# Attention and a gated expert layer on one core: where the softmax constant is added, who splits the first weights, and how the handover is ordered

### What is the reference?

```python
scores = np.matmul(q, k.transpose(0, 1, 3, 2)) / np.sqrt(D)
scores = np.where(block_i >= block_j, scores, -1000000000.0)   # blocks of 64
attn = np.exp(scores - np.max(scores, axis=-1, keepdims=True))
attn = attn / (np.sum(attn, axis=-1, keepdims=True) + 1e-09)
x = np.matmul(attn, v)             # reshaped to 2304 tokens x 512

p = domain_probs / (domain_probs.sum(-1, keepdims=True) + 1e-09)
for e in range(4):                 # w1: 4 x 512 x 1024, w2: 4 x 1024 x 512
    h = np.maximum(x @ w1[e], 0.0)
    out += p[:, e:e + 1] * (h @ w2[e])
```

### What was edited?

Five things are done. The sum and the constant 1e-9 stand beside each other in `prob_sum`, and `add_eps` is a reduction over pairs instead of an addition of a constant. GpSimd makes both parts of the first expert weights at the end of turn 15 (ScalarE and VectorE did them before), and the loads of these weights are issued three pairs before the end of the loads and not behind them. The first half of stage 0 has bank 1 of its own, so that the second no longer waits for the first to be read out. In the last turn several pieces stand in another order: the products of stage 0 between the transposes and the products with V, the second weights' split later, GpSimd's `scale_tail` ahead of `widen_inverse`. TensorE does 22 transposes of the identity at the start and not 28.

```diff
--- before.py
+++ after.py
@@ -15,6 +15,7 @@
 BLOCK = 64
 BANK = 512
 MASKED = -float(2 ** 30)
+EPS = 1e-9
 
 
 def block_attention_moe(nc, qk, v, gates, w1, w2, out):
@@ -67,7 +68,8 @@
         gate_sum, top = place("gate_sum", [P, N // P], F32, top)
         gate_inv, top = place("gate_inv", [P, N // P], F32, top)
         neg_max, top = place("neg_max", [P, CHUNKS, 2], F32, top)
-        prob_sum, top = place("prob_sum", [P, CHUNKS, 2], F32, top)
+
+        prob_sum, top = place("prob_sum", [P, CHUNKS, 2, 2], F32, top)
         sum_eps, top = place("sum_eps", [P, CHUNKS, 2], F32, top)
         inv_sum, top = place("inv_sum", [P, CHUNKS, 2], F32, top)
         inv_wide, top = place("inv_wide", [P, FULL, 2, D], F32, top)
@@ -160,6 +162,8 @@
         INV_BANK = 7
         LAST = 2
         UP_BANK = 3
+
+        FIRST_UP_BANK = 1
 
         PRODUCTS = ((1, A11, B11), (2, A12, B21), (7, S3, T3), (4, A22, T4), (5, S1, T1), (6, S2, T2), (3, S4, B22))
         FIRST_PART = 4
@@ -288,6 +292,9 @@
 
             return min(max(s - STAGES, 0), STAGES * (BLOCKS - 2))
 
+        def up_bank(s, g):
+            return FIRST_UP_BANK if s == 0 and g == 0 else UP_BANK
+
         def place_in(p):
             return [n for n, _, _ in PRODUCTS].index(p) + 1
 
@@ -382,15 +389,16 @@
                 if p + 1 < PAIRS:
                     load_qk(p + 1)
                 load_v(p)
+                if p == PAIRS - 3:
+                    load_w1(0)
+                    load_w1(1)
+                    load_w2(0)
                 if p == 3:
                     sp.wait_ge(gate_step, GATE_STEPS)
                     sp.dma_start(gates_d.rearrange("e (p t) -> p e t", p=P), gate_own[:, :, :]).then_inc(gates_kept, 16)
                 if p == 4:
                     sp.wait_ge(gates_kept, 16)
                     load_gates(0)
-            load_w1(0)
-            load_w1(1)
-            load_w2(0)
             for s in range(STEPS):
                 b, i = s // STAGES, s % STAGES
                 if s > 0:
@@ -414,7 +422,8 @@
             pool.wait_ge(zeroed, 1)
             nc.gpsimd.affine_select(out=ident[:, :], in_=ident[:, :], compare_op=ALU.not_equal, fill=1.0,
                                     base=0, pattern=[[-1, P]], channel_multiplier=1).then_inc(ident_ready, 1)
-            nc.gpsimd.memset(prob_sum[:, FULL, :], 1.0)
+            nc.gpsimd.memset(prob_sum[:, :, :, 1], EPS)
+            nc.gpsimd.memset(prob_sum[:, FULL, 1, 0:1], 1.0)
             nc.gpsimd.memset(probs[FULL][:, :, :], 0.0).then_inc(zeroed, 1)
 
             def split_qk(p):
@@ -464,21 +473,34 @@
                 nc.gpsimd.tensor_tensor(x_lo[:, x_cols(p)], x_sum[:, p % 2, :], x_hi[:, x_cols(p)].bitcast(F32),
                                         ALU.subtract).then_inc(x_ready, 1)
 
+            def split_first_w1():
+                pool.wait_ge(w1_loaded[0], 16)
+                nc.gpsimd.tensor_scalar(w1_hi[0][:, :, :], w1_raw[0][:, :, :], 1.0, 1.0, ALU.mult,
+                                        ALU.mult).then_inc(w1_hi_done, 1)
+                pool.wait_ge(w1_hi_done, 1)
+                nc.gpsimd.tensor_tensor(w1_lo[0][:, :, :], w1_raw[0][:, :, :], w1_hi[0][:, :, :].bitcast(F32),
+                                        ALU.subtract).then_inc(w1_ready, 1)
+
             def clear_zeros(r):
                 if r == 1:
                     pool.wait_ge(x_done[LAST], PAIRS)
                 nc.gpsimd.memset(w2_hi[r][:, ZERO, :].bitcast(F32), 0.0).then_inc(zeros_ready, 1)
 
             for t in range(PAIRS + 1):
+                if 0 < t < PAIRS:
+                    widen_inverse(t - 1)
                 if t > 0:
+                    scale_tail(t - 1)
+                if t == PAIRS:
                     widen_inverse(t - 1)
-                    scale_tail(t - 1)
                 if t > 2:
                     x_lo_of(t - 3)
                 if t + 1 < PAIRS:
                     split_qk(t + 1)
                 if t < PAIRS:
                     split_v(t)
+                if t == PAIRS - 1:
+                    split_first_w1()
             for p in (PAIRS - 2, PAIRS - 1):
                 x_lo_of(p)
             for r in range(2):
@@ -499,7 +521,7 @@
                     if c == FULL:
                         dst = dst.rearrange("p (a b) -> p a b", a=2)
                     nc.scalar.activation(dst, scores_of(p, c, h), ACT.Exp, bias=neg_max[:, c, h:h + 1],
-                                         accum_out=prob_sum[:, c, h:h + 1]).then_inc(exp_done, 1)
+                                         accum_out=prob_sum[:, c, h, 0:1]).then_inc(exp_done, 1)
 
             def transposed_hi(p, c, n):
                 act.wait_ge(t_filled[n], CHUNKS * p + c + 1)
@@ -575,8 +597,6 @@
                 now, before = t < PAIRS, t > 0
                 if now:
                     exp(t, 0)
-                else:
-                    w1_hi_of(1)
                 if before:
                     transposed_hi(t - 1, 3, 0)
                 if now:
@@ -587,14 +607,18 @@
                     x_hi_of(t - 3)
                 if now:
                     exp(t, 1, (1,))
-                if before:
+                if before and now:
                     transposed_hi(t - 1, 4, 0)
                     transposed_hi(t - 1, 4, 1)
+                if before:
                     move_output(0, t - 1, 0)
                 if now:
                     exp(t, 2)
                 if before:
                     move_output(0, t - 1, 1)
+                if not now:
+                    transposed_hi(t - 1, 4, 0)
+                    transposed_hi(t - 1, 4, 1)
                 if now:
                     transposed_hi(t, 0, 0)
                     transposed_hi(t, 0, 1)
@@ -603,6 +627,7 @@
                     transposed_hi(t, 1, 1)
                 else:
                     w2_hi_of(0)
+                    w1_hi_of(1)
                 if before:
                     move_output(1, t - 1, 0)
                 if now:
@@ -614,11 +639,9 @@
                     move_output(2, t - 1, 1)
                 if now:
                     transposed_hi(t, 2, 1)
-                if t == PAIRS - 1:
-                    w1_hi_of(0)
-            x_hi_of(PAIRS - 2)
             sums_hi_of(0)
             h_hi_of(0, 1)
+            x_hi_of(PAIRS - 2)
             x_hi_of(PAIRS - 1)
 
             for s in range(STEPS):
@@ -653,7 +676,7 @@
 
             def add_eps(p):
                 dve.wait_ge(exp_done, EXPS * (p + 1))
-                nc.vector.tensor_scalar_add(sum_eps[:, :, :], prob_sum[:, :, :], 1e-9).then_inc(eps_added, 1)
+                nc.vector.reduce_sum(sum_eps[:, :, :], prob_sum[:, :, :, :], AX.X).then_inc(eps_added, 1)
 
             def inverse(p):
                 dve.wait_ge(eps_added, p + 1)
@@ -730,7 +753,7 @@
                     dve.wait_ge(gate_step, e - 1)
                     nc.vector.tensor_tensor(gate_sum[:, :], gate_sum[:, :], gate_raw[:, e, :], ALU.add).then_inc(gate_step, 1)
                 dve.wait_ge(gate_step, E - 1)
-                nc.vector.tensor_scalar_add(gate_sum[:, :], gate_sum[:, :], 1e-9).then_inc(gate_step, 1)
+                nc.vector.tensor_scalar_add(gate_sum[:, :], gate_sum[:, :], EPS).then_inc(gate_step, 1)
                 dve.wait_ge(gate_step, E)
                 nc.vector.reciprocal(gate_inv[:, :], gate_sum[:, :]).then_inc(gate_step, 1)
                 dve.wait_ge(gate_step, E + 1)
@@ -754,7 +777,7 @@
                 else:
                     dst = h_sum[r][:, A12:A22 + 1, 0:half]
                 dve.wait_ge(up_done, 2 * s + g + 1)
-                nc.vector.scalar_tensor_tensor(dst, banks[:, UP_BANK, 0:size].rearrange("p (n t) -> p n t", n=2), 0.0,
+                nc.vector.scalar_tensor_tensor(dst, banks[:, up_bank(s, g), 0:size].rearrange("p (n t) -> p n t", n=2), 0.0,
                                                gate[b % 2][:, e, 0:size].rearrange("p (n t) -> p n t", n=2),
                                                ALU.max, ALU.mult).then_inc(h_out, 1)
 
@@ -832,8 +855,6 @@
                     transposed_lo(t - 1, 2, 1)
                 if now:
                     row_max(t, 1)
-                else:
-                    w1_lo_of(1)
                 if earlier:
                     add_output(2, t - 2, 1)
                 if before:
@@ -857,6 +878,9 @@
                     transposed_lo(t, 0, 0)
                 if before:
                     add_output(0, t - 1, 1)
+                if not now:
+                    transposed_lo(t - 1, 4, 0)
+                    transposed_lo(t - 1, 4, 1)
                 if now:
                     transposed_lo(t, 0, 1)
                     row_max(t, 4)
@@ -872,8 +896,7 @@
                     transposed_lo(t, 2, 0)
                 if t == 0:
                     own_gates()
-                if t == PAIRS - 1:
-                    w1_lo_of(0)
+            w1_lo_of(1)
             hidden(0, 1)
             add_output(2, PAIRS - 1, 1)
             scale_output(PAIRS - 1)
@@ -997,7 +1020,7 @@
```

(27 more changed lines are left out.)

### What does the profiler show before the change?

One profiled execution on the slowest core, in us unless ns is written; L12 is line 12 of the kernel. 1 busy time (PEld: TensorE's weight loads), 2 busy tenths in 40 slices (PEclk: granted clock), 3 DMA queues, 4 the chain that ended last, 5 costly groups with the idle time before them and its releaser, 6 DMA issues.

```text
span 1001.0 us, 15760 instructions
## 1 busy us (share of the span) xinstructions
PE 970.4 (97%) x6060; PEld 848.8 (85%) x6060; DVE 723.7 (72%) x1188; ACT 492.4 (49%) x930; POOL 161.5 (16%) x199
## 2 busy tenths in 40 slices
PE   6999999979999999999999999999999999999997
PEld 5878888867888888899999899999989999998886
DVE  5899999967767766676666766666676666677664
ACT  4899999954434334334343344343334343343443
POOL 7488888720000000000000000000000000000000
PEclk9999999999999999999999999999999999999999
DMA  3242222317556557866666666566567566556553
GB/s 103 79 120 78 77 78 77 116 43 252 178 193 218 170 193 237 284 192 219 181 211 208 211 236 220 179 211 207 188 218 239 179 211 208 189 190 199 181 179 117
DMA packets 71003, 176.75 MB, mean 177 GB/s; under 512 B 27024, under 2 KB 27536, under 8 KB 70928
## 3 DMA queue, kind: packets, MB, share of 16 engines
q1 hardware_dynamic: 70928, 175.73, 54.9%
HBM read 154.18 MB, written 21.53 MB: 176 GB/s over the span
## 4 chain that ended last, share of the span: by engine, by line
PE 79%; ACT 8%; DVE 8%; issue 4%; DMA 1%; POOL 0%; DVEq 0%; ACTq 0%; POOLq 0%
PE banks L1000 38%; PE banks L1135 24%; PE banks L1100 12%; ACT probs L501 5%; DVE pT_lo L668 2%; ACT x_moved L512 2%; PE banks L960 2%; ACT pT_hi L507 1%; DVE neg_max L648 1%; PE banks L981 1%; DMA w_raw<-w 1%; DVE sum_eps L656 1%; PE banks L941 1%; DVE x_sum L686 1%; DVE h_lo L788 1%
## 5 line engine op out<-in xcount | busy, mean ns | idle before, releaser
L548 ACT CAST h_hi<-h_sum 128x512 fp32r<-128x512 f32 (+2 forms) x208 | 132.5, 637 | 299.6 <-DVE h_sum L757 194.1
L1000 PE MATMUL banks<-x_lo,w_hi 128*128 128x512 f32 (+1 forms) x640 | 238.1, 372 | 10.3 <-DVE h_sum L757 6.9
L1000 PE MATMUL banks<-x_hi,w_lo 128*128 128x512 f32 (+1 forms) x640 | 236.7, 370 | 0.0
L1000 PE MATMUL banks<-x_hi,w_hi 128*128 128x512 f32 (+1 forms) x640 | 235.6, 368 | 0.0
L757 DVE SCALAR_TENSOR_TENSOR h_sum<-banks,gate 128x512 f32<-128x512 f32 (+1 forms) x160 | 102.0, 637 | 165.3 <-PE banks L1000 164.9
L1135 PE MATMUL banks<-w_hi,h_lo 128*128 128x256 f32 (+1 forms) x672 | 192.2, 286 | 0.3 <-DVE w_lo L704 0.3
L1135 PE MATMUL banks<-w_hi,h_hi 128*128 128x256 f32 x672 | 190.1, 283 | 0.0
L1135 PE MATMUL banks<-w_lo,h_hi 128*128 128x256 f32 x672 | 190.1, 283 | 0.0
L788 DVE TENSOR_TENSOR h_lo<-h_sum,h_hi 128x512 fp32r<-128x512 f32 (+2 forms) x208 | 140.6, 714 | 35.9 <-ACT h_hi L548 30.5
L1000 PEld LDWEIGHTS banks<-x_lo,w_hi 128*128 128x128 f32 x640 | 120.8, 189 | 32.9 <-DVE h_sum L757 7.9
L1000 PEld LDWEIGHTS banks<-x_hi,w_hi 128*128 128x128 f32 x640 | 120.7, 189 | 20.8
(11 more groups left out here) (89 smaller groups left out, 1372.5 us busy)
## 6 DMA issues: line engine op xcount, KB each, us to landing
w_raw<-w SPq DMA_DIRECT2D x160, 512.0 KB, 3.7
w_hi<-sums_d SPq DMA_DIRECT2D x48, 512.0 KB, 5.6
w_lo<-sums_d SPq DMA_DIRECT2D x48, 512.0 KB, 6.6
qk_raw<-qk SPq DMA_DIRECT2D x15, 608.0 KB, 3.8
sums_d<-w_hi SPq DMA_DIRECT2D x16, 512.0 KB, 4.3
sums_d<-w_lo SPq DMA_DIRECT2D x16, 512.0 KB, 5.1
v_raw<-v SPq DMA_DIRECT2D x32, 160.0 KB, 2.9
gate<-gates_d SPq DMA_DIRECT2D x16, 256.0 KB, 6.3
```

The lines of the kernel that those rows point to most:

```text
L548: nc.scalar.copy(h_hi[r][:, first:end, 0:half], h_sum[r][:, first:end, 0:half]).then_inc(h_hi_done, 1)
L1000: last = nc.tensor.matmul(banks[:, UP_BANK, 0:size], a[r][:, g, c * P:(c + 1) * P], b[:, x], start=c == 0 and i == 0, stop=c == KC - 1 and ...
```

### What were the times without the change?

| what | value |
|---|---|
| median of 3 runs | 1004.38 us (1004.13 to 1004.7) |
| the profiled execution | 1002.79 us, its span 1001.0 us |
| busy in the span | PE 97%, weight loads 85%, DVE 72%, ACT 49%, POOL 16% |
| chain that ended last, by engine | PE 79%, ACT 8%, DVE 8%, issue 4% |
| one addition of the constant (DVE L656, 128x10) | 0.17 us, and 1% of that chain with what surrounds it |
| 185 to 195 us: busy of 10 us | PE 9.44, DVE 9.31, ACT 8.97, POOL 8.22 |
| 201 to 205 us: busy of 4 us | PE 0.61, DVE 2.63, ACT 3.09, POOL 0.00 |

### Did it help?

Run time stayed within half a per cent, down by 0.43%.

The changed kernel took 1000.18 us, the median of 8 runs (998.56 to 1002.08), beside 1004.41 us for the kernel before in the same stay on the chip (1003.39 to 1006.43): a ratio of 0.9957, 95% interval 0.9946 to 0.9969. That is 4.2 us less, where 8.4 had been forecast.

The account below looks back on a forecast made before the run. The prediction took TensorE, 97% busy, to set the time, with gains where it idles or runs slowly. Handover 7.6 plus start 1.0 less reduction 0.2 made 8.4 us: 996.0 us, range 994.4 to 999.0.

Parts of the forecast that it names:

- a loss of 0.2 us: Softmax sums in attention: the reduction reads twenty elements and not ten in each of sixteen pairs, costing 0.2 us in all.
- The rival of the prediction: Reduction costs 0.6 us more than the addition's 0.17, per pair on the chain: 9.6 us, about 1005 us; slower 0.02.
- The handover: From attention to the experts: earlier first weights, less half clock, no bank wait and shorter later waits, together about 7.6 us.
- two waits of TensorE: At the handover: 3.39 us for the first weights, 3.2 us of it won, and 1.52 us for stage 0's bank, gone.
- a stretch of half clock: After the handover's wait, clock 0.50 from 205 to 208 us; 3.9 us of slow work takes half, 1.9 us won.
- 1.0 us of later waits: Waits up to 226.52 us hang on VectorE; stage 1's second half starts near 218.8 us, 1.0 us more won.
- GpSimd's split: First expert weights at the handover: subtraction some 2.7 us and cast 1.2 us for 1024 elements, ending near 201.3 us.
- The start, 1.0 us for six fewer transposes: At the kernel's start: six fewer transposes free 1.2 us, of which 1.0 us is counted.
- The strongest doubt: The dear reduction on the chain from the last exp to the next turn: 9.6 us, about 1005 us; slower 0.02.
- The chance of 0.93 for faster: Whole kernel: faster by over 0.2% at 0.93, within 0.2% at 0.05, slower by over 0.2% at 0.02.

Follow-up runs that it names:

- the handover alone: Changed kernel with the addition of the constant, 28 warming transposes and every tile's old address, against the kernel before: 999.60 us against 1003.24, ratio 0.9960.

### Why the direction was right and the size was wrong

The cause of the outcome, outright: gains of 9.9 us in the traces by 216 us (3.65 of them from the softmax sums in the attention phase, 5.2 from the handover, 1.06 at the start), less the 7.06 us that the enlarged sums tile then cost by pushing the expert weights, and all tiles behind it, 32 bytes away from the attention output. With that tile put elsewhere and all the rest of the change kept, the kernel took 992.8 us beside 1003.2 for the kernel before, a ratio of 0.9896; with the push alone, 1009.5 us beside the same 1003.2. As it was made, the change took 1000.2 us beside 1004.4. Without the push the same ratio would have put it near 994 us, just under the forecast range of 994.4 to 999.0: the other terms were not right either, and it is partly luck that the outcome was no further off, since the reduction, forecast as a loss of 0.2 us, gained 3.7 and made up for half of the missing term.

- **The prediction had no term for where tiles lie.** This is the step that failed, for the size of the outcome. It counted the twenty elements of the larger `prob_sum` on VectorE, and put at nothing, without a reason, the 32 bytes by which the tile moves what lies behind it. Twelve matmuls of the first product, 512 columns each, take 2.80 us in the first block and not 2.72, and 2.79 and not 2.75 in the middle ones; from VectorE's third read of that product's sums to its 128th, with what the second product loses (2.75 us and not 2.72 in the first block), this adds 7.06 us. The same stretch takes 675.3 us with the push alone and 668.3 without it. Nothing waits in it and the granted clock is 1.00 in both, so no list of waits names it: it shows in the length of the same group of instructions, before and after.
- **The reduction over pairs was taken for a loss of 0.2 us, and gained about 3.7.** The forecast took 0.17 us for the old addition. That was its last instance, at 200.9 us, when GpSimd was idle, as it was at the first three. The median of the sixteen is 0.76 us. In the kernel before, GpSimd's and VectorE's timelines show why:

```profile
67.91 1.69 POOL L447 TENSOR_TENSOR v_split<-v_raw,v_split 128x320 fp32r<-128x320 f32 x2
...
68.02 0.77 DVE L656 TENSOR_SCALAR sum_eps<-prob_sum 128x10 f32<-128x10 f32 x1 [0.38 <-ACT probs L501]
68.83 0.22 DVE L663 RECIPROCAL inv_sum<-sum_eps 128x10 f32<-128x10 f32 x1
```

  GpSimd's first of two subtractions starts at 67.91 us, and half of 1.69 us is 0.85, so it ends at 68.76; the addition starts at 68.02 and ends at 68.79, just after it. The reduction, in the same place against the same GpSimd work, takes 0.17 us. By the Trainium skill, VectorE: DVE Perf Modes, section Mode 2×_2P, a fp32 addition of a constant uses both of VectorE's read ports, and by SBUF — State Buffer, section Who interferes with whom, one of these is shared with GpSimd under a lock held for a whole instruction; the trace agrees, with 0.76 us beside a busy GpSimd and 0.17 beside an idle one, on the same instruction. Alone in the kernel before, with the old addresses, the reduction gave 999.4 us beside 1003.2, and from one pair's sums to the next 11.78 us passed in place of 12.08. Half of the 0.59 us saved per pair reaches the end. The rival of the prediction, a dear reduction on the chain of each pair, named the right place and had the sign wrong.
- **The handover was sized 7.6 us; it gave 5.2 in the traces, and 3.6 when timed alone.** The forecast added up two waits of TensorE, a stretch of half clock and 1.0 us of later waits. GpSimd's split took 1.06 and 2.39 us, where 3.9 had been forecast; the waits of 3.39 and 1.52 us went, and so did the half clock from 205 to 208 us. What was missed is the end. The forecast had TensorE begin stage 1's second half at 218.8 us; as the last pair's sums came 4.7 us earlier than in the kernel before, that is 214.1. It began at 216.59. Two VectorE subtractions took 1.92 and 2.45 us there (hidden values and weights; just before them two of the same sizes took 0.68 and 1.22), beside two GpSimd subtractions that took 4.19 us together, where one alone took 1.43. That is 2.5 us on VectorE, as much as the start came late, and TensorE waits 1.79 us for the read that comes behind them; no run took this meeting away. The trace of before had the 1.92 us already. With the handover alone the kernel took 999.6 us beside 1003.2, 3.6 us less with an interval of 2.4 to 5.7; that kernel's trace has a new half-clock stretch behind the handover (granted clock 0.74 from 222 to 226 us), so at least there the clock's share of the gain was given back.
- **The start, 1.0 us for six fewer transposes, is not shown, and may be worth more.** The sums of the first pair came 1.06 us earlier in one pair of profiled executions. In the other profiles with 28 transposes that point lies anywhere from 14.7 to 15.9 us (the 28 took from 4.75 to 5.89 us), and in the other one with 22 at 15.3 (the 22 took 4.93 us, and 3.94 in the changed kernel). What follows hides it: all the profiled executions have a wait of TensorE and then a stretch of half clock between 16 and 32 us, and both differ in length from one to the next. An estimate from the mean granted clock of every execution, one less the clock times the span, gives the time lost to the half clock: on average 6.6 us in nineteen executions of the kernel before, 6.1 with the reduction alone, 6.1 with the handover alone, but 3.5 in the changed kernel and 3.7 in the changed kernel with all other tiles at their old addresses, the two that have 22 transposes. Some 2.5 us of gain lie there, near the 3 us by which the whole change at the old addresses (10.5 us, interval 7.4 to 13.3) exceeds its two parts timed alone (3.9 and 3.6). Whether the six transposes do it or the parts together is open: no run changed the transposes alone.
- **The strongest doubt was not the one that counted.** The chance of 0.93 for faster was sound in its direction, with 4.2 us gained; the range of 994.4 to 999.0 us was too narrow for a sum that had left out one term of 7 us, had the sign of another wrong and had sized the handover too large.

### What carries over to other kernels?

When a diff changes the size of a tile, write down which tiles move, and compare one group of instructions that the change does not touch between the two traces; if it got slower without a wait, pad so that the distances return. Read an instruction's duration from its lowest, median and highest, not from one instance: a short VectorE instruction that takes four times its lowest in most places may be waiting for somebody, here for GpSimd, and another form of the same arithmetic may not wait. A sum of waits that vanish was more than the handover gave: ask what the engine behind them does next, and beside whom. And time the parts of a change one by one: where they do not add up to the whole, a part is still unexplained.

### What did the runs show of the hardware?

- **In these runs the speed of the matmuls changed with the distance in SBUF between tiles.** The moving operand of the first product (the attention output) and its stationary one (the expert weights) lay a multiple of 512 bytes apart in the kernel before. With the weights and all behind them 32, 64 or 128 bytes further, twelve matmuls of 512 columns took 2.80, 2.80 and 2.79 us in place of 2.72, and the kernel took 6.2, 6.7 and 5.9 us more (1009.5 beside 1003.2, 1011.2 beside 1004.5, 1009.2 beside 1003.3). With 512 bytes, or with the attention output moved along, it was 2.72 us and no more time (1004.1 beside 1004.5, and 1004.0 beside 1003.3). The second product went from 2.72 to 2.73 to 2.75 us, with 128 and with 32 bytes, though both of its operands moved together; what it shares with its neighbours was not followed up. What lies behind this is not shown, nor whether 256 bytes would do; and since no run moved the weights by themselves, that it is these two operands is the reading that fits, not one that is singled out. The Trainium skill, SBUF — State Buffer, section Who interferes with whom, gives TensorE two independent read ports, for the moving operand and for the weight load; by that rule the distance would be free, and here the measurement differs and decides.
- **Half clock near the start has no fixed length, and the wait in front of it has none either.** TensorE waits 2.45 to 3.07 us around 17 to 21 us in eight of the profiles, and 4.47 to 4.69 us in the other three, the one with the handover alone among them. The granted clock falls behind that wait in every profile (1.00 from 14 to 18 us in all of them, 0.50 to 0.64 from 20 to 24 us). In the kernel before the windows 20 to 24 and 24 to 28 us have 0.55 and 0.59; in the kernel with the handover alone, whose instructions are the same up to there, 0.50 and 0.50, and it is still 0.83 from 28 to 32 us:

```profile
20.00:24.00 4.00, 2.19 (x12) 1.75 (x12) 3.40 (x7) 2.75 (x10) 4.00 (x6) 0.50 0.02 4
24.00:28.00 4.00, 4.00 (x23) 3.28 (x21) 2.06 (x4) 1.16 (x3) 0.77 (x1) 0.50 0.00 0
28.00:32.00 4.00, 4.00 (x29) 3.27 (x27) 2.87 (x7) 3.60 (x13) 0.00 (x0) 0.83 0.00 0
```

  The timelines of the kernel before and then of the handover alone show where the longer wait comes from: VectorE's short work on the gates, which stands ahead of the row maximum that TensorE's next step hangs on, took longer. Its last four instructions took 1.93 us and not 1.15; they ran beside a GpSimd subtraction that began 0.41 us behind their start, and in the kernel before one began 1.09 us behind it. That this meeting is the reason fits the traces and was not tested.

```profile
18.62 1.15 DVE L738 TENSOR_TENSOR gate_own<-gate_raw,gate_inv 128x18 f32<-128x18 f32 x4
20.71 1.08 PE L960 MATMUL banks<-ident,probs 128*128 128x128 f32 x4 [2.96 <-ACT probs L501]
```

```profile
18.93 1.93 DVE L760 TENSOR_TENSOR gate_own<-gate_raw,gate_inv 128x18 f32<-128x18 f32 x4
21.81 1.09 PE L982 MATMUL banks<-ident,probs 128*128 128x128 f32 x4 [4.69 <-ACT probs L522]
```

  From the first pair's sums to the second's it took 18.92 us with the handover alone, and 16.92 in the kernel before: a difference of 2 us between executions that no change made, beside a spread within one kernel's runs of 3.2 us (997.88 to 1001.08 us for nine of its ten; the one profiled, 1005.12, also lost 4.6 us at its end). A gain of 1 us at the start can't be seen in so few runs.
